# Routing stage of an RWKV and two-layer expert kernel: bf16 one-hot tables, a separate gate table, control values computed after the tokens

**Profiler page.** How to read it: one execution, slowest core, us unless ns; L and a number is a source line. 1 busy time by engine, 2 the same in 40 slices (tenths; PEclk the granted TensorE clock), 3 DMA queues, 4 the chain that set the end, 5 groups by cost and what they waited for, 6 DMA issues and landing times.

```text
span 486.7 us, 8925 instructions
## 1 busy us (share of the span) xinstructions
PE 441.5 (91%) x2755; PEld 378.2 (78%) x2755; DVE 385.4 (79%) x612; ACT 310.7 (64%) x516; POOL 92.2 (19%) x87
## 2 busy tenths in 40 slices
PE   6999899786699999999999983699999999999992
PEld 3988888683488888878888861388889888988881
DVE  7798998858578888878888824689898988899880
ACT  1333333230578888878888830479989898989970
POOL 4000000000202233323222210022121122212120
PEclk8999999897799999999999995989999999999997
DMA  8599999608261002777210004487687787101000
GB/s 300 104 256 297 265 286 267 216 1 307 73 236 33 33 21 95 232 266 247 85 33 29 17 18 147 149 279 248 211 282 230 234 287 245 65 24 33 27 16 4
DMA packets 38499, 75.42 MB, mean 155 GB/s; under 512 B 7076, under 2 KB 26622, under 8 KB 38480
## 3 DMA queue, kind: packets, MB, share of 16 engines
q1 hardware_dynamic: 32832, 65.58, 42.6%
q0 software_dynamic: 4096, 9.55, 5.8%
q10 hardware_dynamic: 1552, 0.05, 0.2%
HBM read 70.02 MB, written 8.31 MB: 161 GB/s over the span
## 4 chain that ended last, share of the span: by engine, by line
PE 68%; DMA 11%; DVE 10%; issue 4%; ACT 1%; SPq 1%; DVEq 1%; ACTq 1%; POOL 0%; POOLq 0%
PE bank L792 18%; PE bank L758 16%; PE bank L797 8%; PE bank L769 8%; PE bank L776 6%; DMA wt<-in_w_dram 5%; DMA x_rows<-yrow,sidx 3%; PE bank L679 3%; PE bank L673 2%; PE bank L731 2%; PE bank L745 2%; DMA xrow<-x_rows,gidx 2%; DVE A L904 1%; DMA vT<-in_vT_dram 1%; PE bank L649 1%
## 5 line engine op out<-in xcount | busy, mean ns | idle before, releaser
L1112 DVE TENSOR_TENSOR w_parts<-w1s,w_parts 128x1536 fp32r<-128x1536 f32 x60 | 105.3, 1758 | 31.4 <-ACT w_parts L526 30.7
L1120 DVE TENSOR_TENSOR w_parts<-w2s,w_parts 128x768 fp32r<-128x768 f32 x120 | 109.0, 955 | 1.8 <-ACT w_parts L533 1.7
L526 ACT ACTIVATE w_parts<-w1s 128x1536 fp32r x60 | 88.8, 1483 | 20.0 <-SPq L326 11.1
L758 PE MATMUL bank<-w_parts,xT_hi 128*128 128x512 f32 x360 | 98.5, 404 | 1.2 <-ACT xT_hi L540 1.2
L792 PE MATMUL bank<-w_parts,hT_hi 128*128 128x384 f32 x480 | 96.4, 342 | 0.4
L533 ACT ACTIVATE w_parts<-w2s 128x768 fp32r x120 | 94.6, 837 | 2.7
L792 PEld LDWEIGHTS bank<-w_parts,hT_hi 128*128 128x128 f32 x480 | 82.7, 188 | 7.3 <-issue 7.2
L400 POOL DMA_INDIRECT xrow<-x_rows,gidx x34 | 40.4, 1188 | 206.3 <-DVE gidx L1102 137.2
L758 PEld LDWEIGHTS bank<-w_parts,xT_hi 128*128 128x128 f32 x360 | 67.7, 193 | 14.1 <-ACT xT_hi L540 1.0
L769 PE MATMUL bank<-w_parts,xT_lo 128*128 128x512 f32 x180 | 53.0, 403 | 0.0
L797 PE MATMUL bank<-w_parts,hT_lo 128*128 128x384 f32 x240 | 51.2, 334 | 0.0
(11 more groups left out here) (139 smaller groups left out, 497.8 us busy)
## 6 DMA issues: line engine op xcount, KB each, us to landing
w1s<-in_moe_w_dram SPq DMA_DIRECT2D x16, 1536.0 KB, 7.0
w2s<-in_moe_w_dram SPq DMA_DIRECT2D x16, 1536.0 KB, 7.1
rkt<-in_rk_dram SPq DMA_DIRECT2D x12, 288.0 KB
vt<-in_v_dram SPq DMA_DIRECT2D x8, 336.0 KB, 5.7
vT<-in_vT_dram SPq DMA_DIRECT2D x8, 288.0 KB, 10.8
x_rows<-out_pair SPq DMA_DIRECT2D x4, 576.0 KB, 4.6
wt<-in_w_dram SPq DMA_DIRECT2D x12, 146.4 KB
rkt<-in_rk_dram SPq DMA_DIRECT2D x2, 768.0 KB
```

The lines of the kernel that those rows point to most:

```text
L526: nc.scalar.activation(w1c[:, HI, :, cols], w1s[:, bass.ds(s, 1), :, cols].rearrange("p a k n -> p (a k) n"), ACT.Copy).then_inc(w1_hi[m], 1)
L758: nc.tensor.matmul(h_ps[f][:], xT[HI][:, q, :], w1c[:, z, q, cols], start=(q == 0 and z == HI), stop=False)
L1112: nc.vector.tensor_tensor(w1c[:, LO, :, cols], w1s[:, bass.ds(s, 1), :, cols].rearrange("p a k n -> p (a k) n"), w1c[:, HI, :, cols].bitca ...
L1120: nc.vector.tensor_tensor(w2c[:, LO, ks, :].rearrange("p k n -> p (k n)"), w2s[:, bass.ds(s, 1), ks, :].rearrange("p a k n -> p (a k n)"), ...
```

**Old kernel.**

| what | us |
|---|---|
| median of 3 runs | 489.85 (485.04 to 490.76) |
| the profiled execution, its own time | 488.52 |
| its span in the profile | 486.7 |
| mean granted PE clock | 0.958 of full speed |

**Computes.**

```python
# attention, B=2, H=8, S=768, D=48; cut
for t in range(S):
    cur = einsum('bhd,bhe->bhde', u[None] * kt, vt)
    y[:, :, t] = einsum('bhd,bhde->bhe', rt, state + cur)
    state = wt[:, :, :, None] * state + einsum('bhd,bhe->bhde', kt, vt)
# layer 0, N=1536 tokens, D=384, E=8 experts, F=1024
logits = x @ w_gate + modality_bias[modality_id]
e_idx = argmax(logits, axis=1)
gate_w = softmax(logits)[arange(N), e_idx]
out[mask] = gate_w[mask, None] * (maximum(x[mask] @ w1[e], 0) @ w2[e])   # for each e, mask = e_idx == e
# layer 1: the same without a bias, and an expert keeps only its first `capacity` = 384 tokens;
# a token over the capacity gives a row of zeros
```

**Change tried.** Seven edits, all around the routing. (1) The modality bias and `cap_f` are computed by POOL during attention, not by DVE in front of the layer-0 logits. (2) The one-hot is written to bf16 at once; `ohf` and `tot` are gone. The gate is computed behind the tables, not before the ranks. (3) `in_slot` is bf16 and built by one `tensor_scalar` for each tile against `slot_b`; `in_blk` is bf16, and the tokens get a table `in_tok` of two bf16 planes (tile part and row part). (4) A constant matmul (`lift`) gives empty slots their number above the last token. (5) DVE forms all token numbers and the first two index columns ahead of the control values; POOL issues the first gather straight from `tok`, before it reads any control value. (6) The gate is split by POOL into three bf16 parts, DVE spreads them into `in_gate`, and PE forms a gate table of its own behind 18 blank matmuls; DVE adds the parts up between the two halves of the first w1. DVE reads its three registers later. (7) Expert 8 no longer waits for `lg2_loaded`. Blank matmuls: 12 before the token table, 18 behind it, 8 behind the gate table.

```diff
@@ SP
-                if n == E:
-                    sp.wait_ge(lg2_loaded, 16)
@@ POOL, once, in attention
+            nc.gpsimd.memset(lift[:, 0, :], float(NOBODY // P))
+            nc.gpsimd.memset(lift[:, 1, :], 0.0)
...
+            pool.wait_ge(const_loaded, 48)
+            step(nc.gpsimd.tensor_copy(idf[:], ids[:, :, 0]))
+            for q in range(NMOD):
+                step(nc.gpsimd.tensor_single_scalar(is_mod[:], idf[:], float(q), ALU.is_equal))
+                step(nc.gpsimd.tensor_tensor(dst, is_mod[:]..., mbias[:, q:q + 1, :]..., ALU.mult))
+                if q:
+                    step(nc.gpsimd.tensor_tensor(bias, bias, bpart[:], ALU.add))
+            nc.gpsimd.tensor_copy(cap_f[:], cap_i[:, 0:1]).then_inc(bias_set, 1)
@@ POOL, for each layer
+                pool.wait_ge(gate_ready[m], 1)
+                parts = [gate_parts[:, :, z] for z in range(3)]
+                step(nc.gpsimd.tensor_copy(parts[0], red[:, 2, :]))
+                step(nc.gpsimd.tensor_tensor(part[:], red[:, 2, :], parts[0], ALU.subtract))
+                step(nc.gpsimd.tensor_copy(parts[1], part[:]))
+                nc.gpsimd.tensor_tensor(parts[2], part[:], parts[1], ALU.subtract).then_inc(gate_split[m], 1)
                 if m == 0:
                     pool.wait_ge(x_stored, 16 * (NG // 2))
+                hold()
+                pool.wait_ge(tok_ready[m], 1)
+                gather(tok[:, 0:1])
+                pool.wait_ge(ctl_ready[m], 1)
+                blocks = pool.value_load(...)
+                count = pool.value_load(...)
+                hold()
+                pool.wait_ge(gidx_ready[m], 1)
                 pool.wait_ge(xt_filled[m], 1)
+                gather(gidx[:, 0:1])
@@ PE
                 ins.then_inc(rank_filled[m], 1)
+                for _ in range(12):
+                    keep_warm(h_ps[0][:])
+                nc.tensor.matmul(tab_ps[:, 0:2 * NTAB], ones[:], lift[:]..., start=True, stop=False)
+                for t in range(NT):
+                    if t % (NT // 2) == 0:
+                        pe.wait_ge(places_ready[m], 1 + t // (NT // 2))
+                    ins = nc.tensor.matmul(tab_ps[:, 0:2 * NTAB], in_slot[:, t, :], in_tok[:, t]..., ...)
+                ins.then_inc(tab_filled[m], 1)
                 for _ in range(18):
                     keep_warm(h_ps[0][:])
+                pe.wait_ge(gate_placed[m], 1)
                 for t in range(NT):
-                    ins = nc.tensor.matmul(tab_ps[:, 0:3 * NTAB], in_slot[:, t, :], in_blk[:, t]..., ...)
-                for _ in range(16):
+                    ins = nc.tensor.matmul(gate_ps[:, 0:3 * NTAB], in_slot[:, t, :], in_gate[:, t]..., ...)
+                ins.then_inc(gate_filled[m], 1)
+                for _ in range(8):
                     keep_warm(h_ps[0][:])
@@ DVE, one-hot and ranks
-                step(nc.vector.tensor_tensor(ohf[:], over_t(e_less[:]), over_e(em), ALU.is_equal))
-                nc.vector.tensor_copy(oh[:, 0:NT, :], ohf[:]).then_inc(oh_ready[m], 1)
+                nc.vector.tensor_tensor(oh[:, 0:NT, :], over_t(e_less[:]), over_e(em), ALU.is_equal).then_inc(oh_ready[m], 1)
                 nc.vector.tensor_tensor(lg[:], lg[:], over_e(mx), ALU.subtract).then_inc(exp_in[m], 1)
-                dve.wait_ge(exp_done[m], 1)
-                step(nc.vector.tensor_reduce(gate, eq[:], AX.X, ALU.add))
-                step(nc.vector.tensor_scalar_add(gate, gate, 1e-9))
-                step(nc.vector.reciprocal(gate, gate))
+                dve.wait_ge(oh_ready[m], 1)
                 dve.wait_ge(rank_filled[m], 1)
@@ DVE, tables
+                    for t in range(tiles.start, tiles.stop):
+                        ins = nc.vector.tensor_scalar(in_slot[:, t, :], slot_b[:], within[:, t:t + 1], None, ALU.is_equal)
...
+                n = link(nc.vector.tensor_tensor(blk, blk, r128, ALU.add))
+                slots_of(slice(0, NT // 2))
+                linked(n)
+                step(nc.vector.tensor_tensor(in_blk[:], blk_no[:]..., blk..., ALU.is_equal))
+                nc.vector.tensor_scalar(in_tok[:, :, 1, :], in_blk[:], row_no[:, 0:1], None, ALU.mult)
+                nc.vector.tensor_tensor(in_tok[:, :, 0, :], in_blk[:], tile_tok[:]..., ALU.mult).then_inc(places_ready[m], 1)
+                slots_of(slice(NT // 2, NT)).then_inc(places_ready[m], 1)
+                dve.wait_ge(exp_done[m], 1)
+                step(nc.vector.tensor_reduce(gate, eq[:], AX.X, ALU.add))
+                step(nc.vector.tensor_scalar_add(gate, gate, 1e-9))
+                if m == 1:
+                    step(nc.vector.reciprocal(gate, gate))
+                    step(nc.vector.tensor_scalar(keep, rank, cap_f[:, 0:1], None, ALU.is_lt))
+                    nc.vector.tensor_tensor(gate, gate, keep, ALU.mult).then_inc(gate_ready[m], 1)
+                else:
+                    nc.vector.reciprocal(gate, gate).then_inc(gate_ready[m], 1)
+                dve.wait_ge(tab_filled[m], 1)
+                step(nc.vector.tensor_reduce(tokf[:], tab_ps[:, 0:2 * NTAB]..., AX.X, ALU.add))
+                nc.vector.tensor_copy(tok[:], tokf[:]).then_inc(tok_ready[m], 1)
+                dve.wait_ge(tok_ready[m], 1)
+                nc.vector.tensor_copy(gidx[:], tok[:, 1:2]).then_inc(gidx_ready[m], 1)
+                c = link(nc.vector.tensor_tensor(bcmp[:], blk_no[:]..., cum[:, 1:E + 1]..., ALU.is_ge))
+                linked(c)
+                step(nc.vector.tensor_reduce(ctlf[:, SLOT, :], bcmp[:], AX.X, ALU.add))
+                step(nc.vector.tensor_scalar_add(ctlf[:, WAIT, :], ctlf[:, SLOT, :], float(first_expert(m) + 1)))
...
                 nc.vector.tensor_copy(ctl[m][:], ctlf[:]).then_inc(ctl_ready[m], 1)
+                dve.wait_ge(gate_split[m], 1)
+                nc.vector.tensor_tensor(in_gate[:], in_blk[:]..., gate_parts[:]..., ALU.mult).then_inc(gate_placed[m], 1)
                 s = slot_of(0)
                 w1_low(s, 0, 0)
+                dve.wait_ge(gate_filled[m], 1)
+                nc.vector.tensor_reduce(gates[:], gate_ps[:, 0:3 * NTAB]..., AX.X, ALU.add).then_inc(gates_ready[m], 1)
                 w1_low(s, 0, 1)
-                dve.wait_ge(x_in[m], 16)
-                nc.vector.tensor_copy(gidx[:], tok[:, 1:2]).then_inc(gidx_ready[m], 1)
                 x_low(1)
                 w2_low(s, 0)
+                blocks = dve.value_load(...)
+                count = dve.value_load(...)
+                last = dve.value_load(...)
```

More of the change, by code:

```diff
@@ L198, in rwkv_moe_moe @@
         tab_filled = [sem(f"tab_filled{m}") for m in range(2)]
+        gate_ready = [sem(f"gate_ready{m}") for m in range(2)]
+        gate_split = [sem(f"gate_split{m}") for m in range(2)]
+        gate_placed = [sem(f"gate_placed{m}") for m in range(2)]
+        gate_filled = [sem(f"gate_filled{m}") for m in range(2)]
         ctl_ready = [sem(f"ctl_ready{m}") for m in range(2)]
@@ L204, in rwkv_moe_moe @@
         experts_in = sem("experts_in")
+        tok_ready = [sem(f"tok_ready{m}") for m in range(2)]
         gidx_ready = [sem(f"gidx_ready{m}") for m in range(2)]
@@ L391, in _, with gather @@
             for m in range(2):
-                pool.wait_ge(ctl_ready[m], 1)
-                blocks = pool.value_load(ctl[m][0:1, CUM, E:E + 1], min_val=2, max_val=NBLK + 1)
-                count = pool.value_load(ctl[m][0:1, CUM, E + 1:E + 2], min_val=1, max_val=NBLK)
                 src, dst = x_dram[m], (x_dram[1] if m == 0 else out)
                 wide = src.shape[1]
-                def gather():
-                    hold()
+                def gather(rows):
                     pool.indirect_dma_start(xrow[:, 0:wide], None, src[:, :],
-                                            bass.IndirectOffsetOnAxis(ap=gidx[:, 0:1], axis=0),
+                                            bass.IndirectOffsetOnAxis(ap=rows, axis=0),
                                             bounds_check=bound, oob_is_err=False).then_inc(x_in[m], 16)
@@ L432, in _ @@
                         scatter(b)
-                    pool.wait_ge(gidx_ready[m], b + 3)
+                    pool.wait_ge(gidx_ready[m], b + 2)
                     pool.wait_ge(xt_filled[m], b + 2)
-                    gather()
+                    hold()
+                    gather(gidx[:, 0:1])
                     if not late:
@@ L712, in _ @@
                 ins.then_inc(rank_filled[m], 1)
-                for _ in range(18):
+                for _ in range(12):
                     keep_warm(h_ps[0][:])
+                nc.tensor.matmul(tab_ps[:, 0:2 * NTAB], ones[:], lift[:].rearrange("p a b -> p (a b)"), start=True, stop=False)
                 for t in range(NT):
```

149 lines of the change are left out of this document (71 added, 78 removed).

**Predicted.** PE bounds the kernel, but idles in the routing before each layer's first block, where the change acts. 4.5 (layer 0) + 1.6 (layer 1) - 0.3 + 1.9 (clock) = 7.7 us; 488.52 - 7.7 = 480.8, range 477 to 486.5.

**After the run.** The edit saved 1.2% of the run time.

The changed kernel took 481.5 us in the median of 20 runs (477.47 to 486.33), the kernel before 487.0 (482.55 to 490.92) beside it; the ratio is 0.9883, 95% interval 0.9853 to 0.9913, so about 5.7 us. The forecast was 480.8 with a range of 477.0 to 486.5, and a gain of 7.7 us: the time lies in the range and the direction is right, the gain is three quarters of what was forecast. That the time itself came within 0.7 us is partly luck: the sum starts from the 488.52 of one execution, and the kernel before ran at 487.0 here, which makes up for most of the 2.0 us that the gain fell short.

The account below looks back on a forecast made before the run.

Parts of the forecast that it names:

- the collision: Between the layers: the early expert 8 load's second half lies over the last scatter; 0.3 us charged.
- the clock: First expert block of each layer: shorter PE pauses save one of two cold starts, 1.9 us, ends 0 and 3.8.
- Bias: Layer-0 logits: moving the bias instructions from DVE to POOL during attention saves 1.7 us, layer 0 only.
- One-hot and ranks: Routing on DVE and PE: dropping the bf16 copy and getting ranks sooner saves 0.55 us in each layer.
- Rank chains: DVE behind the ranks: fewer small instructions save 0.7 us in layer 0 and 1.05 in layer 1.
- Tables: DVE's slot tables: twelve one-tile compares at 1.3 us, 0.4 saved in all, ends +0.7 and -0.8.
- Token numbers: Behind the tables: PE's token table, DVE's gate and two steps give `tok` at 118.1 and 306.0 us.
- Control values: Behind the tokens: a 2.4 us chain, ready at 120.5 and 308.4 us, making ACT the bound in both layers.
- Rival C: Before the first gather: POOL's split steps take 1 us each, making POOL the bound; 482.3 or 484.2 us, chance 0.12.
- Rival D: Last scatter of layer 0: expert 8's early load delays it, 8.0 us or more lost, 488.5 to 490.5; chance 0.04.
- Expert 8: Layer 1's start: its load begins at 280.85 us, not 297.7, so layer 1 no longer waits for it.
- B: Routing in both layers: compares cost 1.2 us more each and no clock is gained; 485.1 us, chance 0.15.

Follow-up runs that it names:

- e7: The changed kernel run once more, unaltered, with a profile of its own; ratio to the kernel before 0.989.
- e2: Changed kernel with SP's wait for the layer-1 logits put back in front of expert 8; ratio to the kernel before 0.984.
- e4: Changed kernel with modality bias and capacity back on DVE in front of the layer-0 logits; ratio to the kernel before 0.991.
- e3: Changed kernel with ACT's copy of the first transposed rows ahead of the first two w2 pieces; ratio to the kernel before 0.979, repeated 0.984.
- e1: Changed kernel with 12 more blank matmuls behind the first block's row transposes in both layers; ratio to the kernel before 0.984.
- e5: Kernel before the change with 31 blank matmuls instead of 16 ahead of the first gather's transposes; ratio to the kernel before 0.997.
- e6: e3 with the slot table built by one bf16-writing tensor_tensor per six tiles instead of six one-tile compares; ratio to the kernel before 0.984.
- e9: e3 with experts 4 and 9 loaded only after the second gather, and DVE taking the rows' low part before w1's second half; ratio 0.985.

**Why the prediction was right, and where it was off.**

The sum counted 4.5 us for layer 0, 1.6 for layer 1, -0.3 for the collision and 1.9 for the clock. The marks give 22.70 - 18.55 = 4.15, 18.72 - 17.59 = 1.13, 5.36 - 5.54 = -0.18, and for the clock (from h to y, 7.45 to 7.21 and 7.30 to 7.34) 0.2. That is 5.3, and the ratio says 5.7 (4.2 to 7.2). The clock's 0.2 is that of this execution and of e7; with the 8.4 from h to y that e2 and e4 show in layer 0 it would be about -1.0. The steady blocks shifted as a whole: from the first y to the last scatter 153.5 us before and 153.3 after.

**The step that failed is the clock**, "I count one of two cold starts as gone, 1.9". I gave PE pauses of 1.5 and 2.2 us; they were 2.8 and 2.6, and the clock fell in both layers. (The prediction's own times give 1.65 for the first, 126.85 less 125.2; for the second it shows no working.) In layer 0 most of the difference came from the side that went well: the rows were transposed 15.8 us behind attention's end where the sum has 16.55, since the gather landed in 3.8 us and not 4.5 (SP starts the load that waits for it at 125.49) and the transposes ran at full clock, 0.54 and not 0.9. The first matmul came 0.35 later than forecast, 18.55 and not 18.2. In layer 1 the rows were as forecast and the matmul was 0.5 late, 17.59 and not 17.1. So what made the rows earlier made the pause longer, as ACT set the start. In e3 the pauses are 1.5 and 1.2 us and the clock did not fall. The price of 1.9 for a cold first block was also too high: the worth is 1.4 and 1.6 (e1), and without the change 0.7 and 0.9 (e5), where in layer 0 PE then waits 1.57 us for the second gather, which the sum had not in it.

**Mis-sized terms**, layer 0:
- Bias: forecast 1.7, found 1.8 (e4).
- One-hot and ranks: 0.55, found 1.77 - 1.29 = 0.48.
- Rank chains: 0.7, found 0.5. `blk` has to be waited for twice in a row (115.84 to the slots at 116.28), where one tenth was allowed for it.
- Tables: 0.4 won, found 0.2 lost (2.73 to 2.94 us). A one-tile compare takes 0.163 us from start to start, inside the bounds of 0.08 and 0.21 but above the 0.11 that I took. The Trainium skill had warned of it (VectorE: DVE Perf Modes, "The TRN2 errata"): small tiles pay the fixed cost each time. The trace agrees, with 0.98 us for six small ones and 0.87 for one of the same size in all (e6). The two estimates that the prediction worked out from its figures for the twelve, 2.3 and 1.1 us, stand on either side of the 1.96 measured.
- Token numbers: 1.6 behind the tables (116.5 to 118.1), found 1.0 (119.22 to 120.23). This one came out cheaper: PE's part was done at 119.68, before DVE had the gate at 119.85, so nothing of the time allowed for a late PE was needed.
- Control values: 2.4 behind the tokens, found 2.7, because their last instruction took 0.45 and not 0.19 (below).

Together these make ACT start at 13.8 behind attention's end and not 13.3. The 1.45 from control values to w1 and the 4.3 from there to the rows were right. In layer 1 the control values came 0.75 later than forecast (11.5 behind the logits and not 10.8) and ACT followed 0.2 sooner behind them: 1.1 of the 1.6.

**What held.** That control values, not tokens, would set the start, and that the change gives nearly all of their gain back: they are 0.2 us earlier in layer 0 and 1.4 later in layer 1, though the gather is issued 5.5 and 4.1 earlier. Rival C fell: POOL's split took 1.07 us (120.00 to 121.07), less than the 1.6 I gave it. Rival D fell: the last scatter took 2.94 us and not 7.5, and S was never more than 0.45 over its length before. Expert 8 was worth 1.03 us at ACT's start and some 0.9 net (e2); the prediction's times imply 1.05 (310.90 less 308.4 + 1.45), inside layer 1's 1.6. No rival took the forecast's place; of B, the dear compares and the clock not gained came true, at half its price for the compares (0.66 us a layer instead of 1.2).

**What to carry to other kernels.**

Before pulling one result of a small serial chain ahead of the other, list for each what waits for it and for how long the waiting engine has work in between: here the tokens moved 5.9 and 4.4 us and the start only 4.2 and 1.1, because ACT waits for the control values and then did half of w2 ahead of the rows. Three lines of reordering there (e3) gained 3.4 us by the marks of y and 3.0 at the second block, against 5.3 of the whole change. Judge such a gain by a mark further on: e9 won 0.7 us to y and had none of it left a block later. A pause shortened to 2.8 and 2.6 us still cost the clock here, and results that come earlier on one side of it lengthen it. A fast first block is worth only what the next transfer lets through, so look for a load that starts on the same event as that transfer.

**What was not expected of the hardware.**

A DVE instruction beside POOL's issue of an indirect DMA can be held up: the cast of the control values took 0.45 us at 122.48, inside POOL's 121.70 to 122.95, and 0.19 at 121.02 before the change, with POOL idle. In layer 1 of the changed kernel it was the instruction at 306.04, with POOL's issue from 305.45 to 306.51, and the cast behind it took 0.19 again:

```profile
306.04 0.45 DVE L1135 TENSOR_SCALAR ctlf<-cum 128x9 f32<-128x9 f32 x1
...
306.53 0.19 DVE L1138 CAST ctl<-ctlf 128x63 int32<-128x63 f32 x1
```

The instructions before it under the same issue took their usual 0.18, and the two short ones behind overlap it. In both places the long instruction ends with POOL's issue: at 122.93 and 122.95, at 306.49 and 306.51. All ten profiles of kernels with the early gather show it in both layers: it takes 0.35 to 0.46 us there and ends at most 0.05 before the issue does. So a short DVE instruction that starts late under such an issue is held until about its end, here for 0.2 to 0.3 us, once for each issue. Which instructions it hits, and why not the earlier ones, no run was made to find.
